# Attention and two MLP layers on one core: the order of transposes and value products within an attention block

## The diff under test

In a block the transposes of both tiles now follow each other, then come the transposes of the next pair's clusters (block 3) or its cluster scores (block 0), and the value products come behind them. The lists of the other engines are as they were.

```diff
@@ -985,8 +985,11 @@
                 if scoring:
                     scores(g, 2 * i)
                     scores(g, 2 * i + 1)
-                if not (first and one < 0) and (scoring or one < 0):
-                    turn(g, one)
+                for t in (one, two):
+                    if not (first and t < 0) and (scoring or t < 0):
+                        turn(g, t)
+                if ahead and i == 3:
+                    turn_clusters(g + 1)
                 if ahead and i == 0:
                     cluster_scores(g + 1)
                 if not (first and i < VFIRST):
@@ -994,10 +997,6 @@
                     values(g if i >= VFIRST else g - 1, third // 3, third % 3, ahead)
                 if ahead and i == 0:
                     turn_scores(g + 1)
-                if ahead and i == 3:
-                    turn_clusters(g + 1)
-                if not (first and two < 0) and (scoring or two < 0):
-                    turn(g, two)
```

## What the kernel has to compute

```python
q_assign = np.argmax(np.einsum('bhsd,hcd->bhsc', q_n, c_n), axis=-1)
k_assign = np.argmax(np.einsum('bhsd,hcd->bhsc', k_n, c_n), axis=-1)
mask = q_assign[:, :, :, None] == k_assign[:, :, None, :]
scores = np.where(mask, scale * np.matmul(q, k.transpose(0, 1, 3, 2)), -1000000000.0)
scores = scores - np.max(scores, axis=-1, keepdims=True)
attn = np.exp(scores)
attn = attn / (np.sum(attn, axis=-1, keepdims=True) + 1e-09)
x = np.matmul(attn, v)                      # then laid out as 1536 x 512
h = x @ w_in                                # 512 -> 2048
x = (np.maximum(h, 0.0) + np.log1p(np.exp(-np.abs(h)))) @ w_out
h = x @ m_in                                # second layer, a rational function of h
g = P(h) / (Q(h) + 1e-06)
out = g @ m_out
```

## Baseline

| | before |
|---|---|
| median of 3 runs (lowest to highest) | 794.45 us (794.09 to 794.7) |
| profiled execution, its own time | 794.37 us |
| span of the profile | 792.6 us |
| TensorE matmul busy | 766.7 us (97%) |
| VectorE, ScalarE, GpSimd busy | 550.0, 483.7, 266.4 us |
| granted TensorE clock | 0.999 |

### Its profile

One profiled execution on the slowest core, in us unless ns is written; L12 is line 12 of the kernel. 1 busy time (PEld: TensorE's weight loads), 2 busy tenths in 40 slices (PEclk: granted clock), 3 DMA queues, 4 the chain that ended last, 5 costly groups with the idle time before them and its releaser, 6 DMA issues.

```text
span 792.6 us, 13553 instructions
## 1 busy us (share of the span) xinstructions
PE 766.7 (97%) x4337; PEld 672.1 (85%) x4337; DVE 550.0 (69%) x1023; ACT 483.7 (61%) x973; POOL 266.4 (34%) x288
## 2 busy tenths in 40 slices
PE   3799999999999999999999999999999999999997
PEld 1676766677676999999999999999998998999896
DVE  3878988988975753433433355598878878788886
ACT  2677777877774433433433343377777777777774
POOL 2455555554644950000000046652222222222222
PEclk9999999999999999999999999999999999999999
DMA  7667457556522420000000024410001001001001
GB/s 184 133 166 181 107 151 178 151 123 165 131 50 64 118 66 1 1 1 1 0 0 0 13 95 131 120 40 1 1 1 41 0 1 40 0 0 40 0 0 40
DMA packets 24465, 50.26 MB, mean 63 GB/s; under 512 B 3952, under 2 KB 6000, under 8 KB 24432
## 3 DMA queue, kind: packets, MB, share of 16 engines
q1 hardware_dynamic: 24400, 49.81, 24.2%
q10 hardware_dynamic: 32, 0.05, 0.0%
HBM read 26.25 MB, written 3.15 MB: 37 GB/s over the span
## 4 chain that ended last, share of the span: by engine, by line
PE 85%; DVE 8%; issue 4%; ACT 2%; DVEq 1%; DMA 1%; POOL 0%; ACTq 0%
PE bank_s L1080 33%; PE bank_t L1037 17%; PE bank_o L1037 16%; PE bank_t L959 6%; PE bank_o L977 6%; PE bank_s L935 5%; DVE neg_max L705 2%; DVE probsT L725 1%; PE bank_o L911 1%; DVE x_lo L732 1%; DVE cl_one L701 1%; PE bank_o L919 1%; DVE cl_is L692 1%; DVE q_lo L674 1%; DVE cl_is L689 0%
## 5 line engine op out<-in xcount | busy, mean ns | idle before, releaser
L420 POOL TENSOR_TENSOR g_lo<-el_q,g_hi 128x384 fp32r<-128x384 f32 x64 | 65.3, 1021 | 198.8 <-ACT g_hi L608 198.8
L353 POOL TENSOR_SCALAR probs<-probs,row_inv 128x768 f32<-128x768 f32 x96 | 85.7, 906 | 108.6 <-DVE row_inv L718 108.6
L480 ACT ACTIVATE probs<-bank_s,neg_max 128x768 f32<-128x768 f32 x96 | 86.5, 902 | 54.8 <-DVE neg_max L705 54.8
L705 DVE TENSOR_REDUCE neg_max<-bank_s 128x1 f32<-128x768 f32 x96 | 91.5, 953 | 11.5 <-PE bank_s L935 9.3
L959 PEld LDWEIGHTS bank_t<-ident,probs 128*128 128x128 f32 x576 | 65.1, 141 | 34.4 <-POOL probs L353 24.3
L959 PE MATMUL bank_t<-ident,probs 128*128 128x128 f32 x576 | 82.6, 278 | 7.9 <-ACT probsT L491 3.4
L935 PE MATMUL bank_s<-k_op,q_op 80*128 80x384 f32 (+1 forms) x384 | 83.7, 361 | 3.1 <-DMA k_op<-clT 2.3
L1037 PE MATMUL bank_o<-x_hi,win_lo 128*128 (+1 forms) x256 | 86.1, 336 | 0.0
L1037 PE MATMUL bank_t<-x_hi,win_lo 128*128 (+1 forms) x256 | 86.1, 336 | 0.0
L1080 PE MATMUL bank_s<-g_hi,wout_hi 128*128 128x384 f32 x256 | 86.0, 336 | 0.0
L1037 PE MATMUL bank_t<-x_hi,win_hi 128*128 (+1 forms) x256 | 85.9, 336 | 0.0
(11 more groups left out here) (110 smaller groups left out, 1629.3 us busy)
## 6 DMA issues: line engine op xcount, KB each, us to landing
stage<-in_w SPq DMA_DIRECT2D x32, 256.0 KB, 2.9
stage<-in_m SPq DMA_DIRECT2D x32, 256.0 KB, 2.7
k_op<-k_hi SPq DMA_DIRECT2D x32, 192.0 KB, 3.2
q_op<-q_hi SPq DMA_DIRECT2D x16, 384.0 KB, 4.6
raw_q<-in_qT SPq DMA_DIRECT2D x8, 384.0 KB, 3.3
raw_k<-in_kT SPq DMA_DIRECT2D x8, 384.0 KB, 3.8
k_op<-k_lo SPq DMA_DIRECT2D x16, 192.0 KB, 4.9
q_op<-q_lo SPq DMA_DIRECT2D x16, 192.0 KB, 4.8
```

What stands on the lines that cost most here:

```text
L353: pool.tensor_scalar(probs[:, t % 4], probs[:, t % 4], row_inv[:, t % 4:t % 4 + 1], 1.0, ALU.mult, ALU.mult).then_inc(normed, 1)
L420: pool.tensor_tensor(g_lo[:, f % NG], el_q[:, f % 4], g_hi[:, f % NG].bitcast(F32), ALU.subtract).then_inc(r_ready, 1)
L480: act.activation(probs[:, t % 4].rearrange("p (i n) -> p i n", i=2), bank_s[:, 2 * (t % 2):2 * (t % 2) + 2, 0:HALF], ACT.Exp, bias=neg_max ...
L705: dve.tensor_reduce(neg_max[:, t % 4:t % 4 + 1], bank_s[:, 2 * (t % 2):2 * (t % 2) + 2, 0:HALF], mybir.AxisListType.XY, ALU.max, negate=Tr ...
```

## Measured

Change in run time: +7.0%.

| | before | after |
|---|---|---|
| median (lowest to highest) | 794.58 us (794.09 to 794.73) | 850.05 us (849.67 to 850.78) |
| ratio, 95% interval | | 1.0704 (1.0691 to 1.0716) |
| span of the profile | 792.6 us | 848.5 us |
| granted TensorE clock | 0.999 | 0.999 |

A forecast was written before the change was run, and what follows sets the result against it. The prediction took TensorE to set the pace in attention, now held up by the first tile's copy. 46 blocks x 1.1 us = 51 us, MLP layers only moved later: 794.45 + 51 = 845 us, range 829 to 858.

The forecast's parts named there:

- The direction and the mechanism: Attention blocks: slower (chance 0.94), as the second tile's transposes wait for the first tile's copy, ending 3.36 us after the scores start.
- the exponential that the prediction named: ScalarE's exponential of the block's first score tile, starting 1.99 us after the scores start, ahead of the copy at 2.88.
- two terms: Attention stage: 46 blocks, each 1.1 us longer, together 51 us.
- The count: Attention stage: 46 of 48 blocks lose time, as the first two have no pair of transposes.
- The size: Each attention block: 3.4 + 0.78 + 1.44 = 5.62 us against 4.52, 1.1 us more.
- The way to the other side: Attention blocks: first tile's copies in time, only the removed switch left, at most 0.1 us a block, about 790 us; faster 0.04.
- the hole: TensorE idle before the second tile's transposes, reachable at 2.45 us but not startable before about 3.4: about 1 us a block.

## Afterwards

### Why the prediction was right

**The direction and the mechanism: right.** The prediction said that with nothing between them the second tile's transposes must wait for the copy of the first tile out of the one pair of transpose banks, and that this copy stands behind the exponential of scores made in the same block. The changed kernel took 850.05 us against a forecast of 845 (829 to 858) and 794.58 before. TensorE's idle time before the transposes rose from 7.9 to 56.0 us; ScalarE's copy ended 46.9 us of these 56.0, in 46 waits.

**The main cause of the 55.5 us, as the runs showed it,** is this wait: 1.18 us in front of the second tile's transposes in an undisturbed block (one of the last pair of heads, which prepares no next pair). The cleanest test is a pair of kernels in which GpSimd's normalisation had been made early: the changed kernel with that took 855.56 us, and with the wait for the copy taken away as well 805.07, 50.5 us less. The kernel before with the same early normalisation takes 801.81, so 50.5 of 53.8 us hang on the wait. (The kernels without the wait leave the first tile's probabilities out of the value products; all instructions stay.) Moving the copies forward instead, with nothing left out, brought 855.56 down to 823.13 us: ScalarE's copy went ahead of the exponential that the prediction named, and VectorE's ahead of a row maximum, and the two were not told apart.

**What the prediction did not see** is a second chain of nearly the same length: row maximum, inverse row sum, GpSimd's normalisation of the second tile. It lets the second transposes start 3.30 us after a block's scores, the copy 3.52. With only the wait for the copy taken away the kernel took 846.18 us, 3.9 us less than the changed kernel, and TensorE waited 46.1 us for GpSimd instead. Before the change 1.44 us of value products lay over the ends of both chains.

The Trainium skill, in "Perfetto Trace Analysis", section Matmuls, advises to rotate independent groups of matmuls through different PSUM banks, so that the evacuation of one overlaps the next group. The trace agrees so far as it goes: two tiles back to back through one pair of banks waited 1.18 us in each undisturbed block. No run here gave the second tile banks of its own.

**The sum: two terms were off, against each other, and that is luck.** The forecast was 46 blocks of 1.1 us, 51 us. It was 42 blocks of 1.31 us on average, 54.8 us, and 1.0 us in the last block and the rest of attention behind it. The count was too high because the first pair's blocks 2 to 4 (counted from 0) hold no value products: there the two tiles' transposes had stood back to back before, but for the small cluster transposes between them in block 3, and the first pair's sixth block still starts at 40.86 us instead of 40.79. That leaves 43 blocks. The size was too low for two reasons. The prediction read one block, the sixth of a pair, and added it up as 5.62 us against 4.52; that block came to 5.73. In an undisturbed block the second transposes start 3.52 us after the scores, 0.14 behind the copy's end, where 3.4 was taken. And the blocks differ: those of the last pair went from 4.32 to 5.74 us, in the other pairs the loss is 0.87 us in the fourth block and 1.63 us in the second. Either error alone would have left the sum in the range (842 us with 43 blocks of 1.1, 855 us with 46 of 1.31).

**The way to the other side: wrong, without weight.** The prediction said that, if the copies came in time after all, only one switch between kinds of matmul would be left, up to 0.1 us a block, and the time would be about 790 us. With only the wait for the copy taken away it was 846.18, as the second chain then holds the transposes. With both waits gone, the new order took 4.37 to 4.39 us in undisturbed blocks, the old one with the same early normalisation 4.33, and the whole kernel 805.07 against 801.81 us. So there was nothing to win. Where the last 3.3 us come from was not settled; in that kernel TensorE still waited 10.2 us for GpSimd and ScalarE between 40 and 250 us.

**What the prediction took as sure and held:** no other slack took up the hole but for a part of it in the fourth blocks. The chain runs from a block's scores to its second transposes and from there over the value products to the next scores. The MLP layers took 540.83 us after and 540.81 before.

### What to carry to other kernels

Before two uses of one buffer are moved together, follow the buffer's release through the lists of the engines that empty it: here a copy of half a microsecond came only after a maximum and an exponential of work that the waiting engine had just made. Work that seems to stand in the way between two such uses may be the cover for that chain, and its length is a first estimate of what moving it costs (here 1.44 us of cover, 1.42 us lost in a block of the last pair). When a wait is taken away and little is won, look at the new releaser: two chains of like length hid each other here, and only both edits together showed the price.

### What the runs showed of the hardware

The inverse row sums, moved ahead of the row maximum, cost the kernel before 7.3 us (801.81 us), which was not expected of two instructions of 0.16 us on 128x2 values. Two instructions of VectorE grew by it, each once in a pair of heads.

The larger loss is in the fourth block of a pair, which went from 5.20 to 6.25 us. There VectorE's comparison that marks each token's cluster (`cl_one`) took twice as long. The copy out of the transpose bank, which stands further down in VectorE's list, came 2.25 us after the block's scores instead of 1.62, and TensorE's transposes waited for it. The comparison from 40 to 290 us (count, busy us, mean ns) and one such wait, in the kernel before:

```profile
L701 DVE TENSOR_TENSOR cl_one<-cl_is,cl_first 128x384 f32<-128x384 f32 x6 | 6.1, 1018 | 0.0
175.00 0.55 PE L959 MATMUL bank_t<-ident,probs 128*128 128x128 f32 x3 [0.24 <-DVE probsT L725]
```

and with the inverse row sums first:

```profile
L701 DVE TENSOR_TENSOR cl_one<-cl_is,cl_first 128x384 f32<-128x384 f32 x6 | 11.7, 1956 | 0.0
180.46 0.55 PE L959 MATMUL bank_t<-ident,probs 128*128 128x128 f32 x3 [0.87 <-DVE probsT L725]
```

What changed beside the comparison is GpSimd: with the normalisation done earlier, its subtraction for the next pair's keys (`k_lo`) ran from 176.40 to 178.23 and the comparison from 176.69 to 178.64; before, the subtraction began at 172.74, when more than half of the comparison (from 172.16, 1.02 us) was over.

The smaller loss is in the first block of a pair, which went from 5.44 to 5.83 us. There VectorE's addition to the row sums stands beside an instruction of GpSimd:

```profile
193.08 1.28 POOL L360 TENSOR_TENSOR win_lo<-stage,win_hi 128x512 fp32r<-128x512 f32 x1 [1.89 <-ACT win_hi L463]
193.28 1.10 DVE L712 TENSOR_SCALAR row_sum_g<-row_sum 128x2 f32<-128x2 f32 x1
```

It took 1.10 us and ended at 194.38, 0.02 behind GpSimd's; in the changed kernel with the inverse first and both copies late another took 1.24 us beside the same GpSimd line. From 40 to 290 us the mean of this instruction went from 179 to 329 ns in the kernel before. The Trainium skill, in "SBUF — State Buffer", section Who interferes with whom, says that a tensor_scalar of VectorE can, when its operands meet certain conditions, take the port pair that it shares with GpSimd, and that whichever issues second waits until the first is done. The two rows of the addition agree.

The other four blocks of a pair changed by at most 0.17 us each, downward where they changed by more than 0.03. That the neighbours on GpSimd are the whole of the 7.3 us was not tested.
